# Output products of an MLP taken product by product for two pairs of row tiles, with the split of the gates in two parts for both pairs

## What was changed

`project` takes each of the seven products for both pairs before the next product, so that six matmuls in a row write to the same half bank instead of three. It signals after the fourth product (`gates_read`), waits for the four gates before the first product and for the three sums before the fifth. Chunk 3 takes twelve matmuls in a row for each half bank. VectorE splits the four gates of both pairs with one cast and one subtraction of 1024 columns, then the three sums of both pairs with one each of 768 columns. In block 0, chunk 2 is held in `y_sb` rather than in `m_sb`, its cap comes earlier, several weight steps move, and the low part of x of block 1 waits on GpSimd for the split gates of chunk 1.

```diff
@@ gates of block 0, chunk 2, in y_sb
+        def middle(b, c):
+            if isinstance(b, int) and (b, c) == (0, 2):
+                return y_sb.rearrange("p t d -> p (t d)")
+            return m_sb[:, c % 2, :]
@@ GpSimd
             def x_low(b):
                 pool.wait_ge(x_high, b)
+                if b == 1:
+                    pool.wait_ge(g_split, 3)
@@ TensorE, project
-                for q in range(2):
-                    twin = 2 * c + q
-                    pe.wait_ge(g_split, 2 * chunk_at(b, c) + q + 1)
...
-                    if twin < SEVEN:
-                        for n, (gate, weight, (bank, half)) in enumerate(PRODUCTS):
-                            mm = multiply(ps_y[:, bank, half * HALF_M:(half + 1) * HALF_M], q, gate, twin, weight,
...
+                at, last = chunk_at(b, c), isinstance(b, int) and b == NB - 1
+                twins = (2 * c, 2 * c + 1)
+                pe.wait_ge(g_split, 2 * at + 1)
+                if isinstance(b, int) and b == 0:
...
+                    wait_weights(twins[1])
...
+                if c < CHUNKS - 1:
+                    for n, (gate, weight, (bank, half)) in enumerate(PRODUCTS):
+                        if n == 4:
+                            pe.wait_ge(g_split, 2 * at + 2)
+                        for q, twin in enumerate(twins):
                             mm = multiply(ps_y[:, bank, half * HALF_M:(half + 1) * HALF_M], q, gate, twin, weight,
                                           HALF_M, twin == 0 and n < 4, twin == SEVEN - 1 and bank > 1)
+                        if n == 3:
+                            mm.then_inc(gates_read, 1)
+                else:
+                    for bank in range(2):
+                        for half in range(2):
+                            o = ps_y[:, bank, half * HALF_M:(half + 1) * HALF_M]
+                            for q, twin in enumerate(twins):
+                                for row in range(2):
+                                    mm = multiply(o, q, (0, 2, 1, 3)[2 * bank + row], twin,
+                                                  2 * row + half, HALF_M, False, q == 1 and row == 1)
+                        if last and bank == 0:
+                            mm.then_inc(last_rows, 1)
+                mm.then_inc(projected, 2)
@@ ScalarE, block 0
             tanh_log(0, 0)
+            copy_second_h()
             take_reciprocals(1, 1)
-            exp_of(0, 1)
-            copy_second_h()
-            tanh_log(0, 1)
-            weights_high(5)
+            tanh_softplus(0, 1)
             x_high_part(1)
             tanh_softplus(0, 2)
+            weights_high(5)
@@ VectorE, the split
+            def split_part(b, c, part):
                 at = chunk_at(b, c)
...
+                if part == 0:
+                    src, to = middle(b, c).rearrange("p (q w) -> p q w", q=2), slice(0, 4)
...
+                    if c > 0:
+                        dve.wait_ge(gates_read, 3 * b + c)
+                    elif due(at):
+                        dve.wait_ge(projected, 2 * at)
+                else:
+                    src, to = s_sb.rearrange("p q j t -> p q (j t)"), slice(4, 7)
+                    if due(at):
+                        dve.wait_ge(projected, 2 * at)
+                parts = 1 if c < CHUNKS - 1 else 2
+                hi, lo = [x[:, :, to, :].rearrange("p q j t -> p q (j t)") for x in (gh, gl)]
+                nc.vector.tensor_copy(hi, src).then_inc(g_hi, parts)
+                dve.wait_ge(g_hi, 2 * at + part + parts)
+                nc.vector.tensor_tensor(lo, src, hi.bitcast(F32), ALU.subtract).then_inc(g_split, parts)
@@ VectorE, block 0
             weights_low(3)
-            weights_low(4)
             cap(0, 1)
             take_reciprocals(1, 1)
+            lower_weights(4)
             prepare(0, 0)
+            cap(0, 2)
             split(0, 0)
-            cap(0, 2)
             prepare(0, 1)
             split(0, 1)
+            lower_sums(4)
             cap(0, 3)
             prepare(0, 2)
-            split(0, 2)
+            split_part(0, 2, 0)
             weights_low(5)
+            split_part(0, 2, 1)
             prepare(0, 3)
```

More of the change, by code:

```diff
@@ L258, in attention_mlp @@
         g_hi = sem("g_hi")
+        gates_read = sem("gates_read")
         g_split = sem("g_split")
@@ L394, in hidden_banks, with gates @@
             return ps_h[:, 2 * (c % 2):2 * (c % 2) + 2, :].rearrange("p a b -> p (a b)")
-        def gates(c):
-            return m_sb[:, c % 2, :].rearrange("p (q j i t) -> p q j i t", q=2, j=2, i=2)
+        def middle(b, c):
+            if isinstance(b, int) and (b, c) == (0, 2):
+                return y_sb.rearrange("p t d -> p (t d)")
+            return m_sb[:, c % 2, :]
+        def gates(b, c):
+            return middle(b, c).rearrange("p (q j i t) -> p q j i t", q=2, j=2, i=2)
         block = top.enter_context(nc.Block())
@@ new lines, in project @@
+                twins = (2 * c, 2 * c + 1)
+                pe.wait_ge(g_split, 2 * at + 1)
+                if isinstance(b, int) and b == 0:
+                    if c == 0:
+                        pe.wait_ge(rt_taken, 4)
+                    wait_weights(twins[1])
+                elif c == 0:
+                    pe.wait_ge(y_taken, 2 * b)
+                if c < CHUNKS - 1:
[3 more added lines that the diff above has]
+                        for q, twin in enumerate(twins):
@@ L897, in project @@
                             mm = multiply(ps_y[:, bank, half * HALF_M:(half + 1) * HALF_M], q, gate, twin, weight,
                                           HALF_M, twin == 0 and n < 4, twin == SEVEN - 1 and bank > 1)
[L899 to L905, removed]
@@ L906, in project @@
-                    mm.then_inc(projected, 1)
+                        if n == 3:
[10 more added lines that the diff above has]
+                            mm.then_inc(last_rows, 1)
@@ L1052, in exp_of @@
             def exp_of(b, c):
-                m, g = m_sb[:, c % 2, :], chunk_at(b, c)
+                m, g = middle(b, c), chunk_at(b, c)
                 act.wait_ge(cap_done, g + 1)
@@ L1244, in cap @@
             def cap(b, c):
-                if due(chunk_at(b, c) - 1):
+                if isinstance(b, int) and (b, c) == (0, 2):
+                    dve.wait_ge(x_scaled, 2 * KC)
+                elif due(chunk_at(b, c) - 1):
                     dve.wait_ge(g_split, 2 * (chunk_at(b, c) - 1))
                 dve.wait_ge(h_done, chunk_at(b, c) + 1)
-                nc.vector.tensor_scalar(m_sb[:, c % 2, :], hidden_banks(c), 20.0, None, ALU.min).then_inc(cap_done, 1)
+                nc.vector.tensor_scalar(middle(b, c), hidden_banks(c), 20.0, None, ALU.min).then_inc(cap_done, 1)
             def cap_first(half):
@@ L1259, in gate @@
                 dve.wait_ge(tanh_m, chunk_at(b, c) + 1)
-                nc.vector.tensor_tensor(m_sb[:, c % 2, :], hidden_of(b, c), m_sb[:, c % 2, :],
+                nc.vector.tensor_tensor(middle(b, c), hidden_of(b, c), middle(b, c),
                                         ALU.mult).then_inc(g_mul, 1)
             def sums_of_gates(b, c, twins, made):
-                g, s = gates(c)[:, twins], s_sb[:, twins]
+                g, s = gates(b, c)[:, twins], s_sb[:, twins]
                 dve.wait_ge(g_mul, chunk_at(b, c) + 1)
@@ L1280, in prepare @@
                     sums_of_gates(b, c, slice(0, 2), sums_until(b, c))
-            def split_g(b, c, q, made):
+            def split_part(b, c, part):
                 at = chunk_at(b, c)
[L1284 to L1288, removed]
-                else:
[L1290 to L1301, removed]
@@ new lines, in split_part @@
+                if part == 0:
+                    src, to = middle(b, c).rearrange("p (q w) -> p q w", q=2), slice(0, 4)
+                    if c < CHUNKS - 1:
+                        dve.wait_ge(s_made, sums_until(b, c + 1))
+                    else:
+                        dve.wait_ge(g_mul, at + 1)
+                    if c > 0:
+                        dve.wait_ge(gates_read, 3 * b + c)
+                    elif due(at):
+                        dve.wait_ge(projected, 2 * at)
+                else:
+                    src, to = s_sb.rearrange("p q j t -> p q (j t)"), slice(4, 7)
+                    if due(at):
+                        dve.wait_ge(projected, 2 * at)
@@ L1303, in split @@
+                parts = 1 if c < CHUNKS - 1 else 2
[3 more added lines that the diff above has]
+                nc.vector.tensor_tensor(lo, src, hi.bitcast(F32), ALU.subtract).then_inc(g_split, parts)
             def split(b, c):
-                for q in range(2):
-                    split_g(b, c, q, sums_until(b, c + 1))
+                split_part(b, c, 0)
@@ L1307, in _ @@
+                if c < CHUNKS - 1:
+                    split_part(b, c, 1)
             y_flat = y_sb.rearrange("p t d -> p (t d)")
@@ L1377, in one_block @@
                         sum_y_early(b - 1)
```

(4 more changed lines are left out.)

## The program it belongs to

```python
attn_out = _attn_ref(**attn_kwargs)              # (4, 8, 576, 64)
x = attn_out.transpose(0, 2, 1, 3).reshape(2304, 512)
h = x @ w_in                                     # w_in: 512 x 2048
sp = np.where(h > 20.0, h, np.log1p(np.exp(np.minimum(h, 20.0))))
g = h * np.tanh(sp)
return (g @ w_out).astype(np.float32)            # w_out: 2048 x 512
```

## The kernel as it stood

| what | value |
|---|---|
| time, median of 3 runs | 613.92 us (613.05 to 615.72) |
| the profiled execution: its own time | 612.56 us |
| the profiled execution: span | 610.5 us |
| granted TensorE clock, mean | 0.999 |
| TensorE busy | 601.4 us (99%) |
| VectorE busy | 491.0 us (80%) |
| ScalarE busy | 402.0 us (66%) |
| GpSimd busy | 243.6 us (40%) |
| chain that ended last, share of TensorE | 82% |

### One profiled run, no edit

How to read it: one execution, slowest core, us unless ns; L and a number is a source line. 1 busy time by engine, 2 the same in 40 slices (tenths; PEclk the granted TensorE clock), 3 DMA queues, 4 the chain that set the end, 5 groups by cost and what they waited for, 6 DMA issues and landing times.

```text
span 610.5 us, 15511 instructions
## 1 busy us (share of the span) xinstructions
PE 601.4 (99%) x6066; PEld 528.1 (87%) x6066; DVE 491.0 (80%) x930; ACT 402.0 (66%) x632; POOL 243.6 (40%) x242
## 2 busy tenths in 40 slices
PE   8999999999999999899999999999999999999997
PEld 5666666666666689899999999999999999999997
DVE  6878878778878779989878779689689688796876
ACT  5978878878878879765655564746556465646552
POOL 3788788889988566201302103104004021021000
PEclk9999999999999999999999999999999999999999
DMA  5678767777766840102102101110121021020000
GB/s 199 194 230 260 210 190 210 222 232 222 210 190 181 216 111 2 35 1 70 36 1 70 34 19 50 34 48 20 34 69 34 0 69 34 0 69 0 35 0 35
DMA packets 44961, 59.20 MB, mean 97 GB/s; under 512 B 4976, under 2 KB 32688, under 8 KB 44912
## 3 DMA queue, kind: packets, MB, share of 16 engines
q1 hardware_dynamic: 44912, 58.54, 32.6%
HBM read 42.60 MB, written 9.51 MB: 85 GB/s over the span
## 4 chain that ended last, share of the span: by engine, by line
PE 82%; POOL 6%; DVE 5%; issue 2%; DMA 2%; SPq 2%; ACT 0%; POOLq 0%; ACTq 0%; DVEq 0%
PE ps_y L882 10%; PE ps_y L881 10%; PE ps_y L883 10%; PE ps_h L870 10%; PE ps_h L868 10%; PE ps_h L869 10%; PE ps_s L714 9%; PE ps_s L788 9%; PE ps_t L756 5%; POOL start_t L589 1%; DMA win_raw<-w_in 1%; DVE wout_lo L1200 1%; POOL qk_a L597 1%; DMA raw_b<-qk_in 1%; DVE t_lo L1205 1%
## 5 line engine op out<-in xcount | busy, mean ns | idle before, releaser
L868 PE MATMUL ps_h<-xb_h,win_hi 128*128 128x256 f32 x576 | 159.4, 277 | 0.6 <-ACT h_second L1077 0.6
L870 PE MATMUL ps_h<-xb_h,win_lo 128*128 128x256 f32 x576 | 159.1, 276 | 0.0
L869 PE MATMUL ps_h<-xb_l,win_hi 128*128 128x256 f32 x576 | 159.1, 276 | 0.0
L1160 DVE TENSOR_SCALAR_CACHE_REDUCE minus_s<-ps_s 128x576 f32<-128x576 f32 x144 | 106.1, 754 | 26.0 <-PE ps_s L714 23.4
L640 POOL TENSOR_TENSOR x_raw<-x_raw,y_sb 128x256 f32<-128x256 f32 x36 | 34.3, 983 | 223.6 <-DMA y_sb<-r_early 130.6
L1056 ACT ACTIVATE m_sb<-m_sb 128x1024 f32<-128x1024 f32 x36 | 38.2, 1060 | 128.3 <-DVE m_sb L1248 128.1
L868 PEld LDWEIGHTS ps_h<-xb_h,win_hi 128*128 128x128 f32 x576 | 108.2, 188 | 1.3 <-ACT h_second L1077 0.8
L870 PEld LDWEIGHTS ps_h<-xb_h,win_lo 128*128 128x128 f32 x576 | 108.1, 188 | 0.0
L869 PEld LDWEIGHTS ps_h<-xb_l,win_hi 128*128 128x128 f32 x576 | 108.1, 188 | 0.0
L881 PE MATMUL ps_y<-wout_hi,gh 128*128 128x256 f32 x360 | 100.9, 280 | 2.6 <-DVE gl L1298 2.6
L882 PE MATMUL ps_y<-wout_lo,gh 128*128 128x256 f32 x360 | 101.4, 282 | 0.0
(11 more groups left out here) (96 smaller groups left out, 1300.9 us busy)
## 6 DMA issues: line engine op xcount, KB each, us to landing
raw_b<-qk_in SPq DMA_DIRECT2D x15, 576.0 KB, 5.0
start_t<-qk_in SPq DMA_DIRECT2D x14, 576.0 KB, 5.1
v_st<-v_in SPq DMA_DIRECT2D x32, 160.0 KB, 4.0
x_transposed<-xt SPq DMA_DIRECT2D x64, 72.0 KB, 4.0
x_raw<-x_transposed SPq DMA_DIRECT2D x9, 512.0 KB, 3.8
y_out<-y_sb SPq DMA_DIRECT2D x18, 256.0 KB, 2.1
qk_b<-qk_a SPq DMA_DIRECT2D x29, 144.0 KB, 2.6
win_raw<-w_in SPq DMA_DIRECT2D x16, 256.0 KB, 5.1
```

Source lines behind the costliest of these rows:

```text
L868: nc.tensor.matmul(o, wh, xb_h[:, k, :], start=(k == 0), stop=False)
L869: nc.tensor.matmul(o, wh, xb_l[:, k, :], start=False, stop=False)
L870: mm = nc.tensor.matmul(o, wl, xb_h[:, k, :], start=False, stop=(k == KC - 1))
L1160: nc.vector.tensor_scalar(minus_s[:, ring(word)], ps_s[:, score_buf(word, m, p), :, 0:SIDE], -1.0, None, ALU.mult, ALU.min, accum_out=neg_ ...
```

## A guess before measuring

TensorE was taken to bound the MLP: 613.9 us, minus 1.2 for block 0, plus 0.6 for the last split, gave 613.3 us; a share of the pace saving made it 612.7 us, range 608.5 to 614.6 us.

## Measured

Run time stayed within half a per cent, up by 0.28%.

The changed kernel took 615.45 us (median of 20 runs, 614.02 to 617.52) against 613.71 us for the kernel before (20 runs, 611.69 to 616.33): a ratio of 1.0028, 95% interval 1.0016 to 1.004. It is slower by 0.28%, where 0.2% faster was forecast, and lies outside the range given. The profiled execution has a span of 613.5 us against 610.5 us.

The account below looks back on a forecast made before the run.

Parts of the forecast that it names:

- that changes to VectorE's work in blocks 1 to 8 are off the path: Blocks 1 to 8: faster or fewer VectorE instructions don't move the end, as VectorE's casts waited 30.4 us for TensorE.
- the larger last split: End of the last block: TensorE needs 1024 columns split instead of 512, which puts 0.6 us on the path.
- Block 0: Before chunk 1: GpSimd work behind the split and a cap ahead shrink the 2.61 us wait; minus 1.2 us net.
- The pace of the output matmuls: All output matmuls: six in a row to one place save about 2.5 ns each, 4 us; chance one in three.
- the share that was taken: Part of the output pace saving counted in the sum: 613.3 us without it, 612.7 us with it.
- The strongest way to slower: Back-to-back outputs and early weight waits in block 0 and last block each cost 1-2 us: 617 us; over 0.5% slower 0.06.

## Looking back

### Why the prediction was wrong

It forecast 612.7 us, 1 us less than before; the changed kernel took 615.45 us, 1.7 us more (ratio 1.0028, 1.0016 to 1.004).

**The main cause of the outcome is at the end of the last block.** TensorE waits 2.1 us for the split of the last chunk, and behind that wait, in more than half of the executions, its granted clock falls to 0.50 for about 3.4 us. From the end of the last hidden chunk to the end of the span the changed kernel needs 23.2 us, the kernel before 19.1 us: 4.1 us lost, of which 2.5 us are the late start of the last output and 1.5 us the slow clock. Up to the end of the last hidden chunk the changed kernel gains 1.86 us. With two edits at the end only (one cap moved, the last chunk pair by pair) the 23.2 us became 19.3 us and the time 611.97 us.

**The step that failed first: that changes to VectorE's work in blocks 1 to 8 are off the path.** It was argued from VectorE's idle time before its casts, 30.4 us in all, and from TensorE having no wait there. Both are true, and remained true. But what matters for the end is how late VectorE is when the last block begins to drain. Under the change the buffers of both pairs come free only when the whole last chunk of the block before is multiplied; so VectorE stands idle for 2.5 us and then does both splits and the sum of y in one piece, and chunk 1's gate comes 1.5 us later against TensorE, in every block. Caps, the three ScalarE functions and gates form a loop of about the length of TensorE's chunk (cap 1.2, ScalarE 5.8 with its two table loads, gate 1.2, sums 1.8 us: 10 us against 10.4 us), so that the lag is handed on from chunk to chunk, until chunk 3, which has no sums, lets VectorE catch up. In blocks 1 to 7 it is gone before TensorE needs anything; in the last block it meets the last split. With the cap of the last block's chunk 2 moved ahead of chunk 1's sums, and nothing else, the wait shrank from 2.1 to 0.4 us and the time fell from 615.45 to 612.92 us.

**The step that was mis-sized: the larger last split.** The prediction put 0.6 us on the path for 1024 columns instead of 512. With the last chunk split pair by pair the wait went from 2.1 to 1.3 us: 0.8 us. The mechanism was right and the size nearly so. The two don't compete, they add: 1.7 us of lag and 0.8 us of size, less 0.4 us, by which the last split is ready ahead of TensorE when both are taken away (its first half ends at 601.26 us, and TensorE comes to it at 601.69).

**The step that was missing: the clock.** No term stood for what a wait does to the matmuls behind it. With 16 matmuls whose results nobody reads put in the wait, the last output began as late as without them, but 1.5 us behind it were saved. The fall came in 12 of 20 executions (medians of 615.7 us with it and 614.8 us without). The kernel before has it as well, in 39 of 74 executions timed beside the experiments (614.8 us with it, 612.2 us without), and with the moves of block 0 alone it was gone (0 of 12). So the change, as it seems, takes a fall away in block 0 and brings one at the end; that the old fall lies behind the 2.6 us wait is argued from these counts, as the one trace of the kernel before has none. This mixture goes far to say why the medians differ by only 1.7 us, where the profiled executions, the kernel before's without the fall and the changed kernel's with it, have spans 3.0 us apart. Without the fall on either side the change costs 2.6 us; the traces account for 1.4 of them (2.5 us at the end and 0.8 in attention, less 1.86), and the rest, at an uncertainty of some 0.7 us, stays open.

**Block 0 was right in direction, and too small.** A net gain of 1.2 us was forecast; the traces show 1.86 us. The mechanism was the one named: with GpSimd's low part of x behind the split, the four sums of chunk 1 took 0.42 us each instead of 0.84, and the wait of 2.6 us is gone, not halved. A second wait went too that the forecast didn't have, 0.6 us for ScalarE's copy of the second hidden chunk. The moves alone gain 1.25 us, the new splits and order of products alone nothing (0.05 us). What came back was one wait of 0.5 us, for the gate of chunk 2. In like executions, without the fall of the clock, the times don't show this gain: the kernel with the moves alone took 613.27 us and the one before 612.68 us on the same chip, with a spread of over 1 us each.

**The pace of the output matmuls didn't change.** One chance in three was given to a saving of up to 4 us from six matmuls in a row to one place. Output chunks of 42 matmuls take 4.98 us in both kernels. The absence of any gap at the changes of place, which the prediction named as the evidence against, was the right reading. One chance in three of 4 us is worth 1.3 us and would have made the forecast 612.0 us; the share that was taken, 0.6 us, is half of that, and no reason was given.

The strongest way to slower was named as back-to-back outputs costing another 1 to 2 us at both ends; that is what happened at one end, with 4.1 us there. The range ended at 614.6 us because only the size of one split was priced, and not the time at which the split could begin.

### What to carry to other kernels

Where the longest engine never waits in a loop, ask of a change to another engine not only whether that engine has idle time, but how much later each of its results becomes ready, and then follow the last iteration, where the work that hid the lag is missing. Put that drain's waits in order before and after: here one instruction of 1.2 us in another place was worth 2.5 us, part of it by the clock. And look at the mean clock of every execution, on both sides, before a difference of medians is explained by two traces: here each kernel had a fall of the clock in half of its executions or more, and the one trace of the kernel before had none. A buffer that two halves of the work shared one by one, and that now comes free for both at once, is such a lag even when every instruction got cheaper.

### What the runs showed of the hardware

- An idle wait of TensorE of 2.1 us was followed, about 1 us behind its end, by 3.4 us at the lower clock (0.50 granted, 213 instead of 118 ns per 256-column matmul) in the profiled execution and, by the mean clock, in 12 of 20 timed ones. Waits of 1.3 us and 0.4 us in the same place left it at 1.00, in 12 of 12 executions each. The wait of 2.6 us in block 0 of the kernel before left it there in the profiled execution, but 39 of 74 timed ones had a mean clock of 0.996 or 0.997 and took 2.6 us longer; with waits of 0.7 and 0.9 us in its place 0 of 12 had. Matmuls whose results nobody reads, put in the wait, kept the clock up at no cost, in 12 of 12.
- The same reduced-fp32 matmuls of 256 columns run at one of two steady paces, about 113.3 or 118 to 119 ns from start to start, whole chunks at a time, with no gap to be seen and a granted clock of 1.00. The hidden chunks 1 to 3 of block 0, the same instructions in every kernel with the moves, took 244.91 - 227.84 = 17.07 us in the changed kernel and 244.10 - 227.67 = 16.43 us in the one with the last chunk pair by pair. All output at the faster pace would save, as an estimate, 1,566 x 5 ns, 8 us. In two traces with other operands in the output the hidden chunks between had another pace, but what sets it was not found.
- Twice the columns in one VectorE instruction cost less than twice the time: a cast of 512 columns took 0.43 us and one of 1024 columns 0.69 us, a subtraction 0.69 and 1.23 us.
- A VectorE sum of 256 columns took 0.83 to 0.85 us while a GpSimd subtraction of 256 columns ran beside it (block 0 of the kernel before), and 0.42 us for the same sums in the changed kernel, where GpSimd's work begins behind them. GpSimd's own took 0.91 to 1.20 us each.
